# Holding GpSimd's subtractions back behind VectorE's one-hot and penalty tiles

## Chip, cores and metric

The kernel runs on one core of a Trainium2 chip. The metric is the device time of one execution in microseconds (us); lower is better. Times in rows are us from the start of the span unless marked ns.

## What is computed

Clustered attention, followed by two gated layers. For each of 16 heads (2 batches of 8 heads; 768 tokens, 64 channels) every query and every key is assigned to one of 16 centroids; a query sees only the keys of its own cluster.

```python
q_assign = np.argmax(np.einsum('bhsd,hcd->bhsc', q_n, c_n), axis=-1)
k_assign = np.argmax(np.einsum('bhsd,hcd->bhsc', k_n, c_n), axis=-1)
mask = q_assign[:, :, :, None] == k_assign[:, :, None, :]
scores = np.where(mask, scale * np.matmul(q, k.transpose(0, 1, 3, 2)), -1e9)
attn = softmax(scores); x = np.matmul(attn, v)
# then, on 1536 tokens of 512 channels:
# x -> rms norm -> (silu(x @ w_gate) * (x @ w_val)) @ w_out -> (s * relu(x @ w_in)**2 + b) @ w_out2
```

## The kernel before, in words

The attention takes roughly the first third of the span, the two layers the rest. Every engine walks through the heads with the same function `main(h, p, x)`: h from -3 to 3 as straight code, then a loop with four heads in its body for h = 4 to 11 (two passes), then h = 12 to 15 as straight code. Work of three heads is mixed in one step: h is attended to, n = h + 1 gets its row maxima, and a = h + 2 gets its clusters. The order on each engine is written out by hand.

TensorE goes through 12 units u of a head. A unit has the score matmuls (L908, L909), the six matmuls with the values of the unit three earlier (L845, closed by L852 twice per head), and, by the table MAX_UNITS, none to two maxima matmuls of head n (L893). These write two PSUM banks in turn, so that a maxima matmul w waits until VectorE has reduced number w - 2. Unit 9 has one small transpose (L880), which is used below as a mark that passes once in each head; unit 10 has the cluster matmuls (L868).

VectorE goes through 24 slots of a head. MAX_SLOTS says where it reduces the maxima (L631, m_half): slots 1, 2, 4, 7, 11 and on. For head a it turns the cluster scores (L641) and takes their maxima (L643), cl_max; GpSimd subtracts them (L390, cl_d); VectorE weights the result (L650) and reduces it again (L653, cl_wmax), GpSimd subtracts again (L396, cl_d). In slot 6 VectorE makes two tiles of 128 x 192 from cl_d: q_hot (L682, one-hot of the query) and k_pen (L684, the penalty of the key), each a comparison of one SBUF tile. In slot 7 it turns both into rows_t (L689, L691). The semaphore cl_dve counts these steps, 8 to a head: 5 after q_hot, 6 after k_pen, 8 after the second transpose.

GpSimd has, beside the two small subtractions for head a, two large ones for head n: k_lo (L409) and then qy (L411), the remainders of K and Q after ScalarE's rounding. Each reads two SBUF tiles of 64 x 768. They start when the small subtractions are issued and done (cl_pool), when the scores of the head before are through (scored) and when the rounded tiles are there (rounded_x).

SyncE issues all transfers in order. In main it waits for qy (semaphore rest) and issues three copies for head n (L290, L290, L291), then a row of zeros (L297), then, after cl_dve has reached 8, four copies of rows_t for head a (L300), then the row of maxima (L306) and the loads of a later head. The first maxima matmul of head n needs all four rows copies of n, which were issued one head earlier.

Of the kernel before, what the change touches and what calls it, by code (L numbers as in the profile page):

```python
# [26 lines left out]
def at(h, per, k):  # L27

    return h * per + k


def wait(eng, sem, value):
    if not isinstance(value, int) or value > 0:
        eng.wait_ge(sem, value)


def attention_and_mlps(nc, qk, q_k, v, cent, w1, w2, rms_g, s_in, b_in, out):
# [27 lines left out]
    with ExitStack() as ctx:  # L65
# [3 lines left out]
        def sem(name):  # L69
            return ctx.enter_context(nc.semaphore(name))  # L70
# [70 lines left out]
        cen_head_set, assigned, cl_dve, cl_pool = (sem(n) for n in ("cen_head_set", "assigned", "cl_dve", "cl_pool"))  # L141
# [76 lines left out]
        N_CLD, N_CLP, N_ROWS, N_REST, N_QKY, N_MD, N_M, N_FB = 8, 2, 5 * DMA, 1, 3 * DMA, 3, DMA, 6  # L218
# [4 lines left out]
        def heads(eng, main):  # L223


            for h in range(-3, NX):
                main(h, h % 2, h % NX)
            with eng.Fori(1, BH // NX - 1) as i:
                for x in range(NX):
                    main(i * NX + x, x % 2, x)  # L230
            for h in range(BH - NX, BH):
                main(h, h % 2, h % NX)

        def live(h):

            return not isinstance(h, int) or 0 <= h < BH
# [111 lines left out]
        @block.gpsimd  # L348
        def _(pool):
            g = nc.gpsimd  # L350
            g.memset(ident[:], 0.0).then_inc(const, 1)
            g.memset(ones[:], 1.0).then_inc(const, 1)
            g.memset(hi_lo_rows[:], 1.0).then_inc(const, 1)
            g.memset(cen_all[:], 0.0).then_inc(const, 1)
            for c in range(NCL):
                last = g.memset(ramp[:, c:c + 1], float(NCL - c))
            last.then_inc(const, 1)
            g.memset(zero_row[:], 0.0).then_inc(const, 1)
            pool.wait_ge(const, 6)
            g.affine_select(out=ident[:], in_=ident[:], compare_op=ALU.not_equal, fill=1.0, base=0,  # L360
                            pattern=[[-1, P]], channel_multiplier=1).then_inc(const, 1)

            g.affine_select(out=hi_lo_rows[:, 0:1], in_=hi_lo_rows[:, 0:1], compare_op=ALU.is_gt, fill=0.0,
                            base=64 + NCL, pattern=[[0, 1]], channel_multiplier=-1).then_inc(const, 1)
            g.affine_select(out=hi_lo_rows[:, 1:2], in_=hi_lo_rows[:, 1:2], compare_op=ALU.is_ge, fill=0.0,
                            base=-(64 + NCL), pattern=[[0, 1]], channel_multiplier=1).then_inc(const, 1)
            g.memset(m_row[:], 0.0).then_inc(const, 1)

            def pad(half):

                t = qkx_all[:, half * NX * S:(half + 1) * NX * S].bitcast(F32)
                g.memset(t[96:128], 0.0).then_inc(padded, 1)
                pool.wait_ge(padded, 2 * half + 1)
                g.memset(t[96:97].rearrange("o (i s t) -> o i s t", i=NX // 2, s=2)[:, :, 1, :], -1.0).then_inc(padded, 1)
                pool.wait_ge(padded, 2 * half + 2)

            pool.wait_ge(const, N_CONST)
            pad(0)
            pool.wait_ge(const_dve, 1)

            def main(h, p, x):
                n, a = h + 1, h + 2
                if isinstance(h, int) and h == -1:

                    pool.wait_ge(cl_pool, N_CLP)
                    pad(1)
                if live(a):

                    pool.wait_ge(cl_dve, at(a, N_CLD, 2))
                    g.tensor_tensor(cl_d[:].rearrange("p j s c -> p (j s) c"),  # L390
                                    cl_t[:].rearrange("p j (s c) -> p (j s) c", c=NCL),
                                    cl_max[:].unsqueeze(2).broadcast_to([P, 2 * KT, NCL]),
                                    ALU.subtract).then_inc(cl_pool, 1)

                    pool.wait_ge(cl_dve, at(a, N_CLD, 4))
                    g.tensor_tensor(cl_d[:].rearrange("p j s c -> p (j s) c"),  # L396
                                    cl_w[:].rearrange("p j s c -> p (j s) c"),
                                    cl_wmax[:].unsqueeze(2).broadcast_to([P, 2 * KT, NCL]),
                                    ALU.subtract).then_inc(cl_pool, 1)
                if live(n):  # L400


                    wait(pool, rest, at(n, N_REST, 0))
                    wait(pool, scored, at(h, U, 0))
                    wait(pool, cl_pool, at(a, N_CLP, 2) if live(a) else 0)
                    wait(pool, qky_in, at(n, N_QKY, 0))
                    pool.wait_ge(rounded_x, at(n, 2, 2))
                    y = (x + 1) % NX
                    g.tensor_tensor(k_lo[:], raw_qk[1 - p][0:D, 1, :], kx[y][0:D, :].bitcast(F32),  # L409
                                    ALU.subtract).then_inc(low, 1)  # L410
                    g.tensor_tensor(qy[1 - p][0:D, :], raw_qk[1 - p][0:D, 0, :], qx[y][0:D, :].bitcast(F32),  # L411
                                    ALU.subtract).then_inc(rest, 1)
                    pool.wait_ge(low, at(n, 1, 1))
                    pool.wait_ge(rest, at(n, N_REST, 1))

            heads(pool, main)


# [666 lines left out]
```

## Time and profile before

| | us |
|---|---|
| median of 3 runs | 901.86 |
| lowest and highest run | 899.17, 906.8 |
| profiled execution: its own time is its span | 914.6 |
| TensorE busy | 869.6 (95%) |
| VectorE busy | 584.1 (64%) |
| ScalarE busy | 325.4 (36%) |
| GpSimd busy | 85.3 (9%) |

The profiled execution took 12.7 us more than the median of the runs. Busy TensorE is not TensorE at its peak: where its clock is granted at half, the same matmul counts twice as long.

### The profile page before, as it was taken

The numbers are of one execution on the slowest core, as the hardware profiler recorded it, in microseconds if no ns is written. First come the engines' busy times: TensorE is split into PE (matmuls) and PEld (weight loads), VectorE is DVE, ScalarE is ACT, GpSimd is POOL, SyncE is SP. The second block draws the span as 40 slices with busy tenths as digits, with TensorE's granted clock in tenths as the row PEclk, the third lists the DMA queues.
The fourth block names the chain that finished last, engine by engine and source line by source line (L and its number), as shares of the span: only waits on it lengthen the run. The fifth ranks groups of instructions, "written<-read, shape, count | busy, mean of one in ns | idle before, by whom it ended". The sixth has DMA issues, their size and how long they took to land.

```text
span 914.6 us, 14656 instructions
## 1 busy us (share of the span) xinstructions
PE 869.6 (95%) x4497; PEld 746.6 (82%) x4497; DVE 584.1 (64%) x1150; ACT 325.4 (36%) x576; POOL 85.3 (9%) x97
## 2 busy tenths in 40 slices
PE   1799999989999999999999999999999999999997
PEld 0589889879899897888788888887888888878886
DVE  5865665766878766544676665555866654557664
ACT  2233333443544455222333342223433332233332
POOL 5322222222322200000000000000000000000000
PEclk9986776997999999999999999999999999999999
DMA  5643333453454221232222343222223333222221
GB/s 132 157 93 78 80 79 79 85 116 78 87 104 88 52 79 45 94 103 80 70 93 93 121 155 113 82 79 69 92 100 111 136 125 103 92 67 95 92 92 57
DMA packets 72951, 85.58 MB, mean 94 GB/s; under 512 B 43632, under 2 KB 43728, under 8 KB 72912
## 3 DMA queue, kind: packets, MB, share of 16 engines
q1 hardware_dynamic: 72912, 85.13, 33.3%
q8 instruction: 17, 0.28, 0.1%
q14 instruction: 22, 0.18, 0.1%
HBM read 69.27 MB, written 3.15 MB: 79 GB/s over the span
## 4 chain that ended last, share of the span: by engine, by line
PE 88%; DVE 5%; issue 5%; ACT 0%; DVEq 0%; POOL 0%; DMA 0%; SPq 0%; ACTq 0%; POOLq 0%
PE psum L845 13%; PE psum L963 7%; PE psum L969 7%; PE psum L964 7%; PE psum L893 5%; PE psum L981 5%; PE psum L998 5%; PE psum L982 5%; PE psum L987 5%; PE psum L999 5%; PE psum L1003 5%; PE psum L908 4%; PE psum L909 4%; PE psum L942 3%; PE psum L947 3%
## 5 line engine op out<-in xcount | busy, mean ns | idle before, releaser
L845 PEld LDWEIGHTS psum<-v_rows,p_all 128*128 128x128 f32 x1152 | 172.8, 213 | 5.6 <-issue 3.7
L845 PE MATMUL psum<-v_rows,p_all 128*128 128x65 f32 x1152 | 168.9, 288 | 0.0
L480 ACT ACTIVATE p_all<-psum 128x384 f32<-128x384 f32 x192 | 93.8, 488 | 183.7 <-PE psum L909 182.2
L631 DVE TENSOR_REDUCE m_half<-psum 128x1 f32<-128x384 f32 x192 | 100.7, 552 | 61.9 <-PE psum L893 56.5
L963 PE MATMUL psum<-qkx,wi_hi 128*128 128x512 f32 x288 | 112.5, 391 | 0.0
L964 PE MATMUL psum<-qkx,wi_lo 128*128 128x512 f32 x288 | 112.1, 389 | 0.0
L763 DVE TENSOR_TENSOR raw_a<-gated,psum 128x512 f32<-128x512 f32 x36 | 24.8, 688 | 124.5 <-ACT gated L520 124.5
L893 PE MATMUL psum<-qkx 128*128 128x384 f32 x192 | 77.4, 461 | 26.9 <-DVE m_half L631 17.3
L451 ACT ACTIVATE wo_hi<-wo_raw 128x512 fp32r<-128x512 f32 x84 | 53.1, 632 | 107.2 <-PE psum L1003 67.4
L789 DVE TENSOR_TENSOR raw_a<-gated 128x512 f32<-128x512 f32 x48 | 33.2, 692 | 71.6 <-ACT gated L542 71.6
L908 PE MATMUL psum<-qkx 128*128 128x384 f32 x192 | 78.9, 411 | 0.0
L520 ACT ACTIVATE gated<-psum 128x512 f32<-128x512 f32 x36 | 21.6, 600 | 159.3 <-PE psum L969 159.3
L594 DVE TENSOR_TENSOR wi_lo<-wi_raw,wi_hi 128x512 fp32r<-128x512 f32 (+1 forms) x84 | 76.7, 914 | 2.1 <-ACT wi_hi L444 2.1
L969 PE MATMUL psum<-qkx,wi_hi 128*128 128x512 f32 x288 | 77.0, 389 | 0.0
L981 PE MATMUL psum<-y_hi,wi_hi 128*128 128x512 f32 x192 | 75.4, 393 | 0.3
L998 PE MATMUL psum<-wo_hi,h_hi 128*128 128x512 f32 x192 | 75.1, 391 | 0.0
L982 PE MATMUL psum<-y_hi,wi_lo 128*128 128x512 f32 x192 | 74.8, 390 | 0.0
L999 PE MATMUL psum<-wo_lo,h_hi 128*128 128x512 f32 x192 | 74.8, 389 | 0.0
L909 PE MATMUL psum<-qy,ky 128*128 128x384 f32 x192 | 71.0, 370 | 0.0
L893 PEld LDWEIGHTS psum<-qkx 128*128 128x128 f32 x192 | 38.1, 224 | 37.4 <-DVE m_half L631 27.0
L444 ACT ACTIVATE wi_hi<-wi_raw 128x512 fp32r<-128x512 f32 (+1 forms) x84 | 67.8, 807 | 2.1 <-DMA wi_raw<-w_dram 2.0
L963 PEld LDWEIGHTS psum<-qkx,wi_hi 128*128 128x128 f32 x288 | 54.1, 188 | 12.1 <-ACT qkx L511 1.0
(113 smaller groups left out, 1385.0 us busy)
## 6 DMA issues: line engine op xcount, KB each, us to landing
wo_raw<-w_dram SPq DMA_DIRECT2D x84, 256.0 KB, 3.1
wi_raw<-w_dram SPq DMA_DIRECT2D x36, 512.0 KB, 3.6
wi_raw<-w_dram SPq DMA_DIRECT2D x48, 256.0 KB, 2.7
raw_a<-qk_dram SPq DMA_DIRECT2D x16, 384.0 KB, 4.7
raw_qk<-q_k_dram SPq DMA_DIRECT2D x16, 384.0 KB, 4.5
v_rows<-v_dram SPq DMA_DIRECT2D x16, 192.0 KB, 4.5
qkx<-rows_t SPq DMA_DIRECT2D x64, 48.0 KB, 2.1
qy<-qkx SPq DMA_DIRECT2D x16, 192.0 KB, 2.5
```

The lines of the kernel that those rows point to most:

```text
L631: d.tensor_reduce(m_half[:, t // 2, t % 2:t % 2 + 1], ps_max[t % NM], AX.X, ALU.max).then_inc(max_taken, 1)
L845: last = t.matmul(ps_pv[e][:, j, 0:VW], p_all[u % NP_][:, q], v_rows[x][:, kt, :], start=(kt == 0 and j == 0), stop=False, skip_group_chec ...
L893: t.matmul(ps_max[w % NM], qx[(x + 1) % NX][:, P * j:P * j + P], kx[(x + 1) % NX][:, HALF * f:HALF * f + HALF], start=True, stop=True).the ...
L908: t.matmul(ps_scores[u % NS], kx[x][:, k], qx[x][:, q], start=True, stop=False)
L909: t.matmul(ps_scores[u % NS], ky[p][:, k], qy[p][:, q], start=False, stop=True).then_inc(scored, 1)
L963: t.matmul(bank, wi_hi[par][:, q], x_hi[:, c, :], start=(c == 0), stop=False)
L964: t.matmul(bank, wi_lo[par][:, q], x_hi[:, c, :], start=False, stop=False)
L969: last = t.matmul(bank, wi_hi[par][:, q], x_lo[:, c, :], start=False, stop=(c == DT - 1))
L981: t.matmul(psum[:, par, :], wi_hi[par][:, q], y_hi[:, c, :], start=(c == 0), stop=False)
L982: t.matmul(psum[:, par, :], wi_lo[par][:, q], y_hi[:, c, :], start=False, stop=False)
L998: t.matmul(psum[:, 4 + r, :], h_hi[par][:, q], wo_hi[par][:], start=first, stop=False)
L999: t.matmul(psum[:, 4 + r, :], h_hi[par][:, q], wo_lo[par][:], start=False, stop=False)
```

## The change

GpSimd gets one wait more in each head that has a head a = h + 2 (all but the last two): before k_lo it waits until VectorE has written q_hot and k_pen of head a. Nothing else is changed.

```diff
@@ -404,6 +404,8 @@
                     wait(pool, scored, at(h, U, 0))
                     wait(pool, cl_pool, at(a, N_CLP, 2) if live(a) else 0)
                     wait(pool, qky_in, at(n, N_QKY, 0))
+                    if live(a):
+                        pool.wait_ge(cl_dve, at(a, N_CLD, 6))
                     pool.wait_ge(rounded_x, at(n, 2, 2))
                     y = (x + 1) % NX
                     g.tensor_tensor(k_lo[:], raw_qk[1 - p][0:D, 1, :], kx[y][0:D, :].bitcast(F32),
```

## Rows read from the trace of the kernel before

**Rows 1.** Page, part 2: TensorE's granted clock in 40 slices of the span.
```profile
PEclk9986776997999999999999999999999999999999
```
**Rows 2.** Windows: stretch, its length, busy us (count) per engine, granted clock, DMA.
```profile
60.60:84.50 23.90, 23.88 (x101) 22.57 (x100) 10.65 (x29) 5.67 (x12) 3.91 (x4) 0.50 0.31 67
...
204.00:217.60 13.60, 11.56 (x45) 11.38 (x46) 6.70 (x19) 3.62 (x7) 4.17 (x3) 0.50 0.28 56
```
**Rows 3.** Tiles q_hot and k_pen: duration ns min/median/max, first and last start us.
```profile
L682 DVE TENSOR_SCALAR q_hot<-cl_d x16: 249/260/2795, 11.9 to 297.1; 128x192 f32<-128x192 f32 x16
...
L684 DVE TENSOR_SCALAR k_pen<-cl_d x16: 246/1861/1895, 14.6 to 298.6; 128x192 f32<-128x192 f32 x16
```
**Rows 4.** Timeline, head 1: start us, us, engine, line, operation.
```profile
54.73 0.56 DVE L631 TENSOR_REDUCE m_half<-psum 128x1 f32<-128x384 f32 x1 [0.71 <-PE psum L893]
54.83 1.81 POOL L409 TENSOR_TENSOR k_lo<-raw_qk,qkx 64x768 f32<-64x768 f32 x1 [0.22 <-issue]
...
55.21 1.56 DVE L682 TENSOR_SCALAR q_hot<-cl_d 128x192 f32<-128x192 f32 x1
...
56.68 1.86 DVE L684 TENSOR_SCALAR k_pen<-cl_d 128x192 f32<-128x192 f32 x1
56.99 0.42 PE L893 MATMUL psum<-qkx 128*128 128x384 f32 x1
...
59.07 0.44 PE L893 MATMUL psum<-qkx 128*128 128x384 f32 x1 [1.65 <-DVE m_half L631]
```
**Rows 5.** Timeline, head 9, from its one-hot tile to the next head's first maxima matmul.
```profile
228.48 0.25 DVE L682 TENSOR_SCALAR q_hot<-cl_d 128x192 f32<-128x192 f32 x1
228.56 1.86 POOL L409 TENSOR_TENSOR k_lo<-raw_qk,qkx 64x768 f32<-64x768 f32 x1 [0.22 <-PE psum L909]
228.65 1.90 DVE L684 TENSOR_SCALAR k_pen<-cl_d 128x192 f32<-128x192 f32 x1
...
232.24 0.52 SPq L290 DMA_DIRECT2D qy<-qkx  x1
...
234.81 2.75 SPq L300 DMA_DIRECT2D qkx<-rows_t  x4
...
242.34 0.60 PE L893 MATMUL psum<-qkx 128*128 128x384 f32 x2
```
**Rows 6.** Timeline, head 8: the second pass of the loop begins.
```profile
205.43 1.02 DVE L631 TENSOR_REDUCE m_half<-psum 128x1 f32<-128x384 f32 x2 [4.78 <-issue]
...
207.91 0.25 DVE L684 TENSOR_SCALAR k_pen<-cl_d 128x192 f32<-128x192 f32 x1
207.94 1.90 POOL L409 TENSOR_TENSOR k_lo<-raw_qk,qkx 64x768 f32<-64x768 f32 x1 [0.24 <-PE psum L909]
```
**Rows 7.** Timeline: the mark in unit 9 of heads 0, 7, 8, 12, 13 and 14.
```profile
48.50 0.27 PE L880 MATMUL psum<-ident,m_row 128*32 128x128 f32 x1
...
196.26 0.27 PE L880 MATMUL psum<-ident,m_row 128*32 128x128 f32 x1
...
221.76 0.27 PE L880 MATMUL psum<-ident,m_row 128*32 128x128 f32 x1
...
290.43 0.27 PE L880 MATMUL psum<-ident,m_row 128*32 128x128 f32 x1
...
310.16 0.27 PE L880 MATMUL psum<-ident,m_row 128*32 128x128 f32 x1
...
325.91 0.27 PE L880 MATMUL psum<-ident,m_row 128*32 128x128 f32 x1
```
**Rows 8.** Chain of waits, head 9: the cluster matmuls and the value matmuls behind them.
```profile
240.24 0.46 PE psum L868 x8
240.70 0.81 PE psum L845 x6
...
241.92 0.61 PE psum L845 x6
```
**Rows 9.** Tile rows_t: its transfers, from issue to landing.
```profile
DMA to landing us min/median/max: 2.0/2.1/3.4
```

## The prediction

> **What bounds the kernel now.** I read the slices of the page first. TensorE is busy nearly throughout, so the question is how fast it is allowed to run and where it is held. The row of its granted clock answers the first half: it is near full from the eleventh slice on, and so in the whole of the two layers, and dips in slices 3 to 7 and in slice 10 [rows 1]. Windows cut at the dips show what they are: stretches in which the clock is granted at 0.50, that is at 1.2 of 2.4 GHz. There are five; the first and the fourth lasted 23.9 and 13.6 us. In the first, TensorE is full of work and does it at half speed [rows 2].
>
> Then I looked at what TensorE did before a dip, in the timeline. In head 1 it is starved. GpSimd starts k_lo at 54.83 while VectorE is busy with a reduction; q_hot comes next and takes 1.56 us, until k_lo is about done; k_pen meets qy and takes 1.86 us. The next reduction of maxima stands behind both on VectorE, and with it the maxima matmul that waits for its bank: two such matmuls start at 56.99 and 59.07, 2.08 us apart, 1.65 of it idle [rows 4]. The clock falls 1.5 us later [rows 2]. Heads 3, 4 and 13 show the same pair of long tiles with a dip behind it: four of the five. The fifth has another cause: at the second pass of the loop VectorE waits 4.78 us for its instructions [rows 6].
>
> The durations of the two tiles over all heads say the same: k_pen takes 0.246 us at best and 1.861 at the median, q_hot 0.249 and 0.260, up to 2.795 [rows 3]. The work is equal in every head, so what is above 0.25 us is waiting on GpSimd. Head 8 is the control: there k_pen started just before k_lo and took 0.25 us, and k_lo 1.90 [rows 6]. Head 9 is the common case: q_hot 0.25 us, then k_lo starts, and k_pen takes 1.90 [rows 5].
>
> So two kinds of loss hang on one collision. A single hold (k_pen alone) costs TensorE a little in a head; a double hold (q_hot and k_pen) starves it long enough that its clock is halved for most of a head or more.
>
> **What the change does.** It adds one wait to GpSimd, in front of k_lo. Behind it in GpSimd's queue stand k_lo, qy and then the first subtraction of the next head, which is wanted some 14 us later; nothing else. In head 9 VectorE would run q_hot at 228.48 and k_pen at 228.65 for 0.25 us, to 228.90; with 0.2 us for the release (k_lo has 0.22 idle before it now), k_lo starts at about 229.1 instead of 228.56: 0.5 us later [rows 5]. In head 1, q_hot at 55.21 and k_pen about 0.17 later end at 55.65, k_lo starts at 55.85: 1.0 us later than now [rows 4].
>
> What goes, head by head, by the mark in unit 9 [rows 7]. First the period that is left when VectorE is not held. From head 13 to head 14 it is 325.91 - 310.16 = 15.75 us, and head 14 has no q_hot and k_pen; it also lacks the cluster matmuls, 0.46 us in the chain, and with them the slow start of the value matmuls behind (0.81 against 0.61) [rows 8]: 15.75 + 0.46 + 0.20 = 16.4. From the other side: heads 9 to 12, all of the single kind, take (290.43 - 221.76) / 4 = 17.17 us each. The two long gaps of TensorE there add up to something under a microsecond, which would give 16.2 to 16.3. I take 16.3.
>
> - Heads 1 to 7: (196.26 - 48.50) = 147.8 us for seven, against 7 x 16.3 = 114.1: 33.7 us go. Three double holds and their half clock make most of it.
> - Head 8: 221.76 - 196.26 = 25.5 us. Its instruction wait and its dip do not come from the collision; nothing goes.
> - Heads 9 to 12: 68.7 against 65.2: 3.5 us.
> - Head 13, a double hold: 310.16 - 290.43 = 19.7 against 16.3: 3.4 us.
> - Head 0, a single hold: 0.9 us, as in heads 9 to 12.
>
> Sum 41.5 us. For the heads before 0 I count nothing; bounds there are a loss of the 0.5 us by which k_lo moves and a gain of the 1.6 us by which k_pen shrinks. The two layers have no GpSimd work and stay.
>
> What hides the later k_lo and qy. SyncE issues the copies of qy first, then those of rows_t. The last of the four rows copies is issued by 234.81 + 2.75 = 237.56 and lands 2.1 us later at the median, 3.4 at most [rows 9]: 239.7, at most 241.0. The next head's first maxima matmul, which needs them, is at 242.34 [rows 5], and will come 0.9 us sooner: 241.4. Shifted by 0.5 us the rows are there at 240.2, 1.2 us ahead; with the slowest landing 0.1 us late. In heads like head 1 the shift is 1.0 us and some 0.7 us are left. This is what is late next, so the cost of the wait lies between nothing and about 0.3 us in each of 14 heads, 4 us. I take nothing, by the median landing.
>
> Is the reverse collision dearer? k_lo of head 8 ran into k_pen's tail and took 1.90 us [rows 6] against 1.81 in head 1 [rows 4], so GpSimd loses some 0.1 us when it comes second. The Trainium skill (SBUF — State Buffer, Who interferes with whom) has a rule that could speak against the change: whichever of the two engines starts first holds the shared ports for its whole instruction, and the other is blocked, also where VectorE reads two SBUF tiles. By it, subtractions that start later might block something further down VectorE's list. In head 9 the tiles that VectorE reads under k_lo and qy after the move are a PSUM bank or one tile for a transpose, so by the rule too the sum stays where it is; no run so far shows what a longer shift would meet.
>
> **To the median.** The execution of the profile took 914.6 us, so its successor comes out at 914.6 - 41.5 = 873.1. The three runs have a median 12.7 lower. If the runs had less half clock than the profiled execution, that part cannot be gained a second time, and the new time is near 873 for both; if the profile adds to every execution alike, the same 41.5 comes off 901.86: 860.4. Nothing in the trace separates the two. I take the middle, 867 us.
>
> **Rivals.**
> - The dips stay. The holds go, but the clock falls for another reason, which the holds only accompany. For it: the fifth dip has no hold before it. Against it: that dip has its own 4.78 us gap, and the single holds of heads 6, 7 and 9 to 12 are followed by no dip, so shorter gaps should be followed by none. Then only the starving goes: 0.9 us in some ten heads and about 2 in four, 17 us in the profiled execution with nothing for the dips, and less if new dips come: 901.86 - 10 to 17 = 885 to 892.
> - Slower: the rows come late. The mechanism is SyncE's order, rows_t behind qy, and its place the first maxima matmul of every head. The margin is 1.2 us. If GpSimd's start moves not by 0.5 but by more than 3 us (a release through VectorE that comes only after the reductions behind k_pen, say), TensorE is starved for 1.8 us in every head, which is what stood before the dips [rows 4]. Heads 9 to 13, which now take (310.16 - 221.76) / 5 = 17.7 us each [rows 7], would then take the 21.1 us (147.8 / 7) of heads 1 to 7: 5 x 3.4 = 17 us more than now, about 919. It decides from a shift of about 3 us; against it, the semaphore count asked for is that of k_pen itself, and the shifts worked out are 0.5 and 1.0.
> - The change doesn't do what it says: the holds come from something other than k_lo and qy, and the tiles stay long: 902. Against it stands head 8.
>
> **How the numbers follow.** The forecast, holds and four dips gone, has a chance of 0.87; its own range is 853 (860.4 and the dip of head 8 shorter as well, 7 us) to 881 (873.1, 4 us of late rows and 4 of a longer dip in head 8). Dips stay: 0.07. Rows late: 0.03. Tiles stay long: 0.03. Measurement tells a difference of about 1% from none, here 9 us. Faster by over 1% takes in the forecast and most of the dips case: 0.92; within 1%: 0.05; slower 0.03. The range goes from 853 to 885, the near end of the dips case.
>
> **What would show it.** Right: k_pen and q_hot at 0.25 us in every head but the first ones; k_lo starting 0.2 us after k_pen; marks 16.3 us apart; one dip of the clock, at the second pass of the loop. Wrong: dips in heads 1 to 7 without a long tile before them; idle time of the first maxima matmul that ends with the landing of rows_t; other VectorE tiles grown under k_lo and qy.

## The result, and the profile after

The changed kernel takes 871.97 us (median of four runs, 871.39 to 874.69) against 904.33 us for the kernel before (four runs, 899.17 to 912.05). The ratio is 0.9663, with a 95% interval of 0.9602 to 0.9723: faster by 3.4%. Ratios here and below compare the faster runs of the two kernels with each other, so that they are not quite the quotients of the medians. Its profiled execution has a span of 870.6 us and took 872.28 us; the span before was 914.6, so 44.0 us went.

The page of the changed kernel, part 2, has one dip of TensorE's clock left, in the ninth slice, where there were six low slices [rows 1]:

```profile
PEclk9999999979999999999999999999999999999999
```

The tiles q_hot and k_pen of the changed kernel: duration in ns as min/median/max, first and last start.

```profile
L684 DVE TENSOR_SCALAR q_hot<-cl_d x16: 249/250/2796, 11.9 to 256.8; 128x192 f32<-128x192 f32 x16
...
L686 DVE TENSOR_SCALAR k_pen<-cl_d x16: 251/253/1511, 14.6 to 257.0; 128x192 f32<-128x192 f32 x16
```

The median of k_pen fell from 1861 to 253 ns [rows 3]. The maxima that remain belong to the very first head, where GpSimd's clearing of a padding area runs beside the tiles; the change doesn't touch that.

Head 1 of the changed kernel, in the timeline, answers to [rows 4]:

```profile
54.28 0.25 DVE L684 TENSOR_SCALAR q_hot<-cl_d 128x192 f32<-128x192 f32 x1
54.45 0.25 DVE L686 TENSOR_SCALAR k_pen<-cl_d 128x192 f32<-128x192 f32 x1
54.62 0.55 DVE L633 TENSOR_REDUCE m_half<-psum 128x1 f32<-128x384 f32 x1
54.96 1.83 POOL L411 TENSOR_TENSOR k_lo<-raw_qk,qkx 64x768 f32<-64x768 f32 x1 [1.27 <-DVE k_pen L686]
...
56.07 0.60 PE L895 MATMUL psum<-qkx 128*128 128x384 f32 x2
```

The reduction that stood 3.3 us behind q_hot (in the timeline of the kernel before, the line below) now starts 0.34 us after it, k_lo follows k_pen's end by 0.26 us, and the two maxima matmuls that were 2.08 us apart are issued back to back (x2 in one row).

```profile
58.47 0.55 DVE L631 TENSOR_REDUCE m_half<-psum 128x1 f32<-128x384 f32 x1
```

The mark in unit 9 of heads 0, 7, 8, 12, 13 and 14, in the timeline of the changed kernel, answers to [rows 7]:

```profile
47.57 0.27 PE L882 MATMUL psum<-ident,m_row 128*32 128x128 f32 x1
...
159.75 0.27 PE L882 MATMUL psum<-ident,m_row 128*32 128x128 f32 x1
...
186.11 0.27 PE L882 MATMUL psum<-ident,m_row 128*32 128x128 f32 x1
...
250.10 0.27 PE L882 MATMUL psum<-ident,m_row 128*32 128x128 f32 x1
...
266.12 0.27 PE L882 MATMUL psum<-ident,m_row 128*32 128x128 f32 x1
...
281.86 0.27 PE L882 MATMUL psum<-ident,m_row 128*32 128x128 f32 x1
```

Heads 1 to 7 take 112.2 us (147.8 before), head 8 26.4 (25.5), heads 9 to 12 64.0 (68.7), head 13 16.0 (19.7), head 14 15.7 (15.8), and the mark of head 0 comes 0.9 us sooner. These differences add up to 44.0 us, all that the span has lost; the two layers behind have not changed.

The ninth slice is the second pass of the loop. The timeline has VectorE's wait in front of a reduction, and the window behind it the clock at 0.53 (columns as in [rows 2]):

```profile
168.59 1.02 DVE L633 TENSOR_REDUCE m_half<-psum 128x1 f32<-128x384 f32 x2 [4.46 <-issue]
```
```profile
169.60:184.00 14.40, 14.37 (x62) 14.33 (x61) 6.93 (x20) 4.61 (x9) 4.11 (x3) 0.53 0.28 55
```

### The profile page after: what moved, and what is told of

Read it like the earlier page. It is cut to its first block, busy times and chain, and to the rows that moved or that the text cites. A ratio compares the mean times of both kernels' runs of the same rounds, so it can differ in the third digit from the quotient of the medians.

```text
span 870.6 us, 14669 instructions
## 1 busy us (share of the span) xinstructions
PE 836.3 (96%) x4497; PEld 720.1 (83%) x4497; DVE 558.0 (64%) x1150; ACT 325.3 (37%) x576; POOL 84.9 (10%) x97
## 4 chain that ended last, share of the span: by engine, by line
PE 93%; issue 1%; DVE 1%; SPq 1%; POOL 0%; ACT 0%; DMA 0%; DVEq 0%; ACTq 0%
PE psum L847 14%; PE psum L965 8%; PE psum L971 8%; PE psum L966 8%; PE psum L983 5%; PE psum L1000 5%; PE psum L984 5%; PE psum L989 5%; PE psum L1001 5%; PE psum L1005 5%; PE psum L895 5%; PE psum L910 5%; PE psum L911 4%; PE psum L944 4%; PE psum L945 4%; PE psum L949 4%
## 5 line engine op out<-in xcount | busy, mean ns | idle before, releaser
L847 PEld LDWEIGHTS psum<-v_rows,p_all 128*128 128x128 f32 x1152 | 156.9, 196 | 4.8 <-issue 4.0
L847 PE MATMUL psum<-v_rows,p_all 128*128 128x65 f32 x1152 | 155.1, 272 | 0.0
L895 PE MATMUL psum<-qkx 128*128 128x384 f32 x192 | 67.3, 417 | 17.2 <-DMA qkx<-rows_t 11.6
L522 ACT ACTIVATE gated<-psum 128x512 f32<-128x512 f32 x36 | 21.6, 600 | 159.3 <-PE psum L971 159.3
L910 PE MATMUL psum<-qkx 128*128 128x384 f32 x192 | 73.8, 384 | 0.0
L911 PE MATMUL psum<-qy,ky 128*128 128x384 f32 x192 | 66.5, 347 | 0.0
L544 ACT ACTIVATE gated<-psum 128x512 f32<-128x512 f32 x48 | 28.8, 599 | 96.3 <-PE psum L989 96.3
```

The lines of the kernel that those rows point to most:

```text
L847: last = t.matmul(ps_pv[e][:, j, 0:VW], p_all[u % NP_][:, q], v_rows[x][:, kt, :], start=(kt == 0 and j == 0), stop=False, skip_group_chec ...
L895: t.matmul(ps_max[w % NM], qx[(x + 1) % NX][:, P * j:P * j + P], kx[(x + 1) % NX][:, HALF * f:HALF * f + HALF], start=True, stop=True).the ...
L910: t.matmul(ps_scores[u % NS], kx[x][:, k], qx[x][:, q], start=True, stop=False)
L911: t.matmul(ps_scores[u % NS], ky[p][:, k], qy[p][:, q], start=False, stop=True).then_inc(scored, 1)
```

## The experiments

Each is an edit of the changed kernel unless it says otherwise. The kernel before was run beside each group; its medians there lay between 901.85 and 912.64 us, its single runs between 899.13 and 925.12. Ratios are to it.

**Which operation holds which.** Waiting for q_hot alone:

```diff
-                        pool.wait_ge(cl_dve, at(a, N_CLD, 6))
+                        pool.wait_ge(cl_dve, at(a, N_CLD, 5))
```

> GpSimd waits for q_hot alone (count 5 in place of 6). Theory A: the operation that starts first holds the other; k_pen starts 0.17 us after q_hot, before GpSimd can be released (0.2 us after q_hot's end), so k_pen too takes 0.25 us in every head: 871 to 875 us, one dip of the clock. Rival: k_lo holds k_pen although it starts after it; then k_pen takes 1.9 us in 14 heads, 1.2 us of TensorE each: about 888 us, still one dip.

Measured: 871.42 us (868.61 to 873.43), ratio 0.9637 (0.957 to 0.9703). The tile k_pen of this kernel:

```profile
L686 DVE TENSOR_SCALAR k_pen<-cl_d x16: 251/253/1512, 14.6 to 253.4; 128x192 f32<-128x192 f32 x16
```

It is as short as with the full wait. In straight code this decides nothing, since the two don't meet: in head 3 k_pen ends at 86.87 us and k_lo starts at 86.96. In the loop they meet; head 5:

```profile
118.60 0.25 DVE L686 TENSOR_SCALAR k_pen<-cl_d 128x192 f32<-128x192 f32 x1
118.76 1.82 POOL L411 TENSOR_TENSOR k_lo<-raw_qk,qkx 64x768 f32<-64x768 f32 x1 [0.47 <-DVE q_hot L684]
```

k_lo starts 0.09 us before k_pen ends and doesn't hold it. In head 8 of the kernel before it started only 0.03 us behind k_pen and did not hold it either [rows 6]. Theory A holds here: the operation that starts second pays. The Trainium skill states the same (SBUF — State Buffer, Who interferes with whom: "Issue order, not op shape, decides who blocks"). The runs agree with it: k_pen takes 1.9 us where GpSimd came first, 0.25 us where it came second.

**No wait, and almost no subtraction.**

```diff
-                    if live(a):
-                        pool.wait_ge(cl_dve, at(a, N_CLD, 6))
...
-                    g.tensor_tensor(k_lo[:], raw_qk[1 - p][0:D, 1, :], kx[y][0:D, :].bitcast(F32),
+                    g.tensor_tensor(k_lo[:, 0:32], raw_qk[1 - p][0:D, 1, 0:32], kx[y][0:D, 0:32].bitcast(F32),
...
-                    g.tensor_tensor(qy[1 - p][0:D, :], raw_qk[1 - p][0:D, 0, :], qx[y][0:D, :].bitcast(F32),
+                    g.tensor_tensor(qy[1 - p][0:D, 0:32], raw_qk[1 - p][0:D, 0, 0:32], qx[y][0:D, 0:32].bitcast(F32),
```

> No wait, but k_lo and qy work on 32 of 768 columns (the rest of the remainders is left out and stays zero), so GpSimd starts as early as before and is done at once. Theory A: q_hot and k_pen 0.25 us, marks 16.0 apart, one dip, 870 to 874 us: the wait itself costs nothing. If the later transfers behind the wait cost something, this kernel is faster than the changed one by up to 0.3 us in each of 14 heads, 867 us. Rival (the tiles are held by something other than these two subtractions): tiles stay long, 895 us or more.

Measured: 865.78 us (865.55 to 866.21), ratio 0.9566 (0.9502 to 0.963). The tile k_pen:

```profile
L689 DVE TENSOR_SCALAR k_pen<-cl_d x16: 247/308/1511, 14.5 to 251.5; 128x192 f32<-128x192 f32 x16
```

(Both tiles are cleared once at the start, so that the rest of them is zero.) So the holds came from these two subtractions: with GpSimd starting as early as before but done at once, the tiles are short and the marks 16.0 us apart. It is 6 us faster than the changed kernel and lies below both figures expected. In the traces 2.0 us of it lie in head 0, whose mark comes at 45.59 instead of 47.57; 3.4 us in head 8, where this run's dip was 6.8 us long and the changed kernel's 13.7 (in e1, with a wait, it is 6.8 as well); 0.4 us in head 14, which has no wait in either kernel. In the heads between, the wait costs nothing.

**The wait in some heads alone.** First in the loop (heads 4 to 11), then in straight code (heads up to 3, 12 and 13):

```diff
-                    if live(a):
+                    if not isinstance(a, int):
```

> The wait stands only in heads 4 to 11. Theory A (the double holds of heads 1, 3 and 13 starve TensorE and its clock falls): those three heads have both tiles long and a dip behind them; marks of heads 0 to 3 lie 22 to 23.5 us apart, heads 5 to 7 at 16.0: 885 to 902 us. Rival B (the gain came from moving the transfers of qy, ky and rows_t, not from the holds): the eight heads of the loop keep more than half of the gain and no dip stands behind a long tile: under 885 us.

Measured: 893.74 us (888.31 to 909.33), ratio 0.9876 (0.9783 to 0.9969). Heads 1, 2 and 3 take 21.1, 21.4 and 18.4 us, heads 4 to 7 16.0, head 13 21.0; dips of 6.8 us stand behind the double holds of heads 1, 2 and 13, and none behind that of head 3. Windows of heads 1 and 2, and the second maxima matmul of head 3, which idled as long as those before a dip:

```profile
60.00:66.80 6.80, 6.80 (x28) 6.80 (x28) 3.48 (x9) 1.33 (x3) 0.00 (x0) 0.50 0.54 104
80.50:87.30 6.80, 6.79 (x27) 6.79 (x28) 4.13 (x12) 1.17 (x3) 0.00 (x0) 0.50 0.60 119
```
```profile
101.56 0.44 PE L895 MATMUL psum<-qkx 128*128 128x384 f32 x1 [1.65 <-DVE m_half L633]
```

Roughly a third of the gain (1.2 of 3.4%, with a wide interval) is left, though most heads wait. The heads were shorter than expected, since the dips were.

```diff
-                    if live(a):
+                    if isinstance(a, int) and live(a):
```

> The wait stands only in heads up to 3 and 12, 13. Theory A: heads 1, 3 and 13 have no dip; in the loop k_pen is held in seven heads, 1.2 us each without a dip (marks 17.2 apart), and head 4 has a double hold with one dip (6 to 13 us): 886 to 894 us, or 881 if head 4 has a single hold. Rival B (dips come at these places of the program, whatever is held): dips in heads 1 to 5 as before, 895 us or more.

Measured: 884.03 us (883.24 to 891.11), ratio 0.9792 (0.9704 to 0.988). That is 2 us under the range expected for a double hold in head 4. Heads 1 to 3 take 16.0 us without a dip. The marks of heads 3 to 5 in the timeline:

```profile
95.03 0.27 PE L882 MATMUL psum<-ident,m_row 128*32 128x128 f32 x1
116.59 0.27 PE L882 MATMUL psum<-ident,m_row 128*32 128x128 f32 x1
133.79 0.27 PE L882 MATMUL psum<-ident,m_row 128*32 128x128 f32 x1
```

Head 4 has a double hold (q_hot 1.58 us, k_pen 1.86) with a dip of 6.8 us: 21.6 us. Heads 5 to 7 and 9 to 11 have a single hold and no dip: 17.2 us. Against 16.0 that is the clean price of a single hold, 1.2 us, and of a double hold with a dip of 6.8 us, 5.6 us (5.0 to 5.4 in the run above; its head 3, without a dip, 2.4).

**Is it the collision or the starving?** Reductions of a constant tile behind k_pen, on VectorE alone, in heads 1 and 3; four or eight of them:

```diff
                                     ALU.is_lt, ALU.mult).then_inc(cl_dve, 1)
+                    if isinstance(h, int) and h in (1, 3):
+                        for f in range(8):
+                            d.tensor_reduce(filler[:, 8 * (h // 2) + f:8 * (h // 2) + f + 1], cen_all[:].rearrange("p h c -> p (h c)"), AX.X,
+                                            ALU.max).then_inc(filled, 1)
```

> The changed kernel; in heads 1 and 3 alone VectorE does four reductions of a constant tile of 128 x 256 behind k_pen, about 1.3 us, as long as a single hold but without GpSimd in it. Theory A: those two heads take 1 us more each, no dip: 872 to 877 us.

Measured: 878.61 us (two runs, 875.96 and 881.26), ratio 0.968 (0.9489 to 0.9871). In the profiled execution, the shorter one, heads 1 and 3 take 16.8 and 16.7 us and have no dip. The median lies 1.6 us above the range expected; the longer run has no trace.

> The same with eight such reductions, about 2.7 us, near a double hold. Theory A (starving alone makes the dip): heads 1 and 3 take 20 to 22 us with a dip of the clock behind each: 879 to 886 us. Rival (the dip needs the collision of VectorE and GpSimd itself): no dip, 2.5 us more in each of the two heads, 875 to 878 us.

Measured: 888.41 us (884.6 and 892.22), ratio 0.9788 (0.9582 to 0.9994); that is above the range of either theory, so the time alone settles little. The timeline of the shorter run does:

```profile
54.74 2.70 DVE L692 TENSOR_REDUCE filler<-cen_all 128x1 f32<-128x256 f32 x8
...
57.96 0.69 PE L901 MATMUL psum<-qkx 128*128 128x384 f32 x1 [1.34 <-DVE m_half L635]
...
91.37 2.70 DVE L692 TENSOR_REDUCE filler<-cen_all 128x1 f32<-128x256 f32 x8
...
94.58 0.44 PE L901 MATMUL psum<-qkx 128*128 128x384 f32 x1 [1.34 <-DVE m_half L635]
```

Both heads starve TensorE for the same 1.34 us. GpSimd has no part in it: k_lo runs beside the reductions at its usual 1.8 us, and they take 2.70 us in both heads. Behind the first gap, the matmul takes 0.69 us, and the window shows the clock at half:

```profile
57.80:64.60 6.80, 6.64 (x27) 6.64 (x27) 4.26 (x13) 1.03 (x3) 0.88 (x1) 0.51 0.54 111
```

Behind the second the clock stays up. Head 1 takes 20.6 us, head 3 18.0. So starving alone can halve the clock: the rival falls. My own theory was too strict, though: the same gap did it once and not the next time. The starving by itself costs 2.0 us, the dip of 6.8 us another 2.6. With four reductions TensorE had no such gap, and no dip.

**How late may GpSimd be?** Three later releases: both turned tiles, the fifth and the sixth reduction of maxima.

```diff
-                        pool.wait_ge(cl_dve, at(a, N_CLD, 6))
+                        pool.wait_ge(cl_dve, at(a, N_CLD, 8))
```

> GpSimd waits for both turned tiles (count 8 in place of 6), 1.1 us later than in the changed kernel. Theory A (the transfers behind qy have a margin of 1.8 us at the median landing of 2.1 us): hidden in the heads, up to 1.1 us in the opening: 872 to 876 us, marks 16.0 apart. Rival (no margin): 14 heads of 17.1 us, 886 us.

Measured: 876.65 us (871.14 and 882.16), ratio 0.9733 (0.9627 to 0.9839); the median is 0.6 us above the range expected, and the longer run has no trace. In head 1 k_lo starts 1.7 us behind q_hot, where it is 0.7 in the changed kernel: 1.0 us later. In the profiled run the mark of head 0 comes 1.3 us later, head 2 is 0.5 us longer and head 4 0.1; the others keep their 16.0 us, apart from the loop's head 8. The transfers are hidden, with little to spare.

```diff
-                        pool.wait_ge(cl_dve, at(a, N_CLD, 6))
+                        pool.wait_ge(max_taken, at(n, U, 5))
```

> GpSimd waits for VectorE's fifth reduction of maxima, 2.5 us later than in the changed kernel. Theory A: the rows land 0.7 us late, marks 16.7 us apart, the wait of the first maxima matmul ends with their landing; a gap that short makes no dip: 876 to 890 us. Rival (margin larger than 2.5 us): 872 to 874 us. Rival (any gap of TensorE halves its clock): 920 us or more.

Measured: 891.83 us (nine runs, 882.54 to 900.98), ratio 0.9826 (0.9781 to 0.9871), just outside the range expected. k_lo starts 3.1 us behind q_hot in head 1, 2.4 us later than in the changed kernel. The first maxima matmul waits for the rows in nearly every head; at the end of head 0:

```profile
52.29 0.61 PE L895 MATMUL psum<-qkx 128*128 128x384 f32 x2 [0.61 <-DMA qkx<-rows_t]
```

Marks are mostly 16.9 us apart, 0.9 more than in the changed kernel, for 0.6 us of waiting. But the claim that gaps so short make no dip failed once, in head 6. There a second gap stood close behind the first, for the row of maxima:

```profile
137.45 0.60 PE L895 MATMUL psum<-qkx 128*128 128x384 f32 x2 [0.64 <-DMA qkx<-rows_t]
...
138.56 0.66 PE L910 MATMUL psum<-qkx 128*128 128x384 f32 x1 [0.50 <-DMA qkx<-m_row_t]
```
```profile
138.80:159.30 20.50, 20.50 (x84) 20.50 (x85) 8.19 (x23) 5.68 (x12) 4.09 (x3) 0.51 0.38 81
```

The clock stayed at half for 20.5 us, and head 6 took 27.2 us. The single gaps of the other heads, up to 1.28 us long, had no dip behind them.

```diff
-                        pool.wait_ge(cl_dve, at(a, N_CLD, 6))
+                        pool.wait_ge(max_taken, at(n, U, 6))
```

> GpSimd waits for the sixth reduction, 3.8 us later than in the changed kernel. Theory A: the rows land 2 us late in every head, a gap as long as a double hold makes, so marks lie 18 us apart and dips stand behind the gaps: 920 to 960 us, slower than the kernel before. Rival (late transfers cost their own length only and make no dip): 14 times 2 us, 895 to 905 us.

Measured: 938.35 us (938.24 and 938.46), ratio 1.0418 (1.0393 to 1.0443): slower than the kernel before. The first late head in the timeline, the window behind it, and the clock in the page:

```profile
55.16 0.73 PE L895 MATMUL psum<-qkx 128*128 128x384 f32 x2 [1.80 <-DMA qkx<-rows_t]
```
```profile
55.20:75.70 20.50, 20.50 (x82) 20.37 (x83) 8.34 (x22) 5.59 (x11) 4.11 (x3) 0.51 0.35 79
```
```profile
PEclk9968697886877989999999999999999999999999
```

A head with a gap and a dip takes 24 to 29 us (20.7 to 20.9 where the dip was only 6.8 us long); while TensorE is slow the rows are in time again, so that the next head often takes 16.0 and the one after it falls in once more. This is the rival on the slower side, brought about by a later release: its mechanism is real and its place was named rightly, but at 919 us it was priced too low. The change stays 1.0 to 1.8 us (2.4 - 0.6) short of the first idling.

**The dip that is left.** All heads as straight code, on every engine:

```diff
-            for h in range(-3, NX):
+            for h in range(-3, BH):
                 main(h, h % 2, h % NX)
-            with eng.Fori(1, BH // NX - 1) as i:
-                for x in range(NX):
-                    main(i * NX + x, x % 2, x)
-            for h in range(BH - NX, BH):
-                main(h, h % 2, h % NX)
```

> The changed kernel with all heads as straight code on every engine, no loop over heads. Theory A (the one dip left has its cause in VectorE's wait for instructions at the loop's second pass): no wait of 4.5 us and no dip, head 8 at 16.0 us in place of 26.4: 858 to 863 us. Rival (straight code waits for instructions as well): several waits of some us with dips behind them, 865 to 880 us.

Measured: 862.06 us (861.82 to 862.46), ratio 0.9572 (0.9554 to 0.9591). Head 8 takes 16.0 us, the wait of 4.5 us in front of a reduction is gone, and the page has no low slice:

```profile
PEclk9999999999999999999999999999999999999999
```

That VectorE waits for its instructions there is a reading: the profile names nothing that ended the wait, and it is gone with the loop. The loop's second pass cost 10.4 us in the changed kernel (26.4 - 16.0) and, by its marks, 9.5 in the one before.

The same without the wait, that is the kernel before in straight code:

```diff
-                    if live(a):
-                        pool.wait_ge(cl_dve, at(a, N_CLD, 6))
```

> All heads as straight code, without the wait. In straight code of the kernel before, GpSimd is ahead of VectorE's q_hot (double hold) while in the loop it came after it (single hold). Theory A: double holds in all heads 1 to 13, each starving TensorE, with dips behind most: 21 to 23 us a head, 925 to 960 us, slower than the kernel before although its loop wait is gone. Rival (the collision costs what it costs in the loop): 13 heads of 17.2 us, 878 us.

Measured: 938.34 us (923.13 to 949.31), ratio 1.0235 (1.0011 to 1.0459). The tiles:

```profile
L677 DVE TENSOR_SCALAR q_hot<-cl_d x16: 260/1556/2797, 11.9 to 319.3; 128x192 f32<-128x192 f32 x16
```
```profile
L679 DVE TENSOR_SCALAR k_pen<-cl_d x16: 247/1858/1870, 14.6 to 320.4; 128x192 f32<-128x192 f32 x16
```

Now the median of q_hot is 1.56 us too: the double hold is the rule in straight code, heads take 18 to 29 us, and the same unrolling that gains 10 us with the wait makes the kernel before slower, though the interval only just leaves out 1. In straight code the one wait is worth 76 us by the medians (938.34 - 862.06), and 61 by the shortest run without it.

**The best version.** Straight code, the wait, and SyncE issuing the rows ahead of the copies behind qy (the block moves up, and its wait for the turned tiles to the block's head):

```diff
+                if live(a):
...
+                    wait(sp, cl_dve, at(a, N_CLD, 8))
+                    sp.dma_start(qx[z][96:97, :].bitcast(F32), zero_row[:]).then_inc(rows_in, DMA)
+                    for g in range(NG):
...
                 if live(n):
...
-                if live(a):
...
-                    sp.dma_start(qx[z][96:97, :].bitcast(F32), zero_row[:]).then_inc(rows_in, DMA)
-                    wait(sp, cl_dve, at(a, N_CLD, 8))
-                    for g in range(NG):
...
```

> All heads as straight code, with the wait, and SyncE issues the row of zeros and the four copies of rows_t ahead of the three copies behind qy. Theory A: in the opening the first maxima of head 1 no longer wait for their rows (2.35 us in the changed kernel, of which the copies behind qy give back some); the heads stay at 16.0 us: 860 to 861.5 us against 862.06 for straight code alone. If the copies of qy and ky now come late, the scores of each head wait and it is slower: over 864 us.

Measured: 860.99 us (860.54 to 861.41), ratio 0.9492 (0.9383 to 0.96). The mark of head 0 comes at 45.95 us instead of 47.12, and all other heads are as before. The two versions ran in different groups, but their runs don't overlap: 861.82 was the fastest of straight code alone. The rows then no longer stand behind qy.

## Why the prediction was right, and where it was off

The measured 871.97 us lies in the range, and the mechanism is the one forecast: two GpSimd subtractions hold VectorE's tiles, VectorE starves TensorE, and TensorE's clock falls behind the longer gaps. Cutting the subtractions (e4) and changing the order (the change itself, e1) show the first link, the filler the second and, in one head of two, the third; e2 and e3 show that it happens head by head where the wait is missing. Four of the five dips went, those named. With that the rival by which the dips have another cause falls, and e4 rules out the one by which something else holds the tiles.

- **The step to the median.** The prediction had 873.1 us for the span of a successor of the profiled execution, and that span is 870.6: 2.5 us less, by the sizes below. Where it failed is the middle between 873 and 860: the runs of the kernel before did have less half clock than its profile, so that the new time is 872 for both. The granted clocks of its later runs say so: 0.978 to 0.983 in the runs of 899 to 902 us, 0.959 to 0.962 in those of 915 to 917, 0.959 in the profile. This was one of the two readings given; the row that would have told them apart, runs of one kernel scattering by tens of us because dips come and go, was there only in part, in the spread of 899.17 to 906.8. Besides, 914.6 is a span, and a run takes 1.7 us more than its span (872.28 against 870.6), so that the profiled execution lay some 14.4 us above the median and not 12.7.
- **The period without a hold.** I took 16.3 us, and it is 16.0. Head 14, from which I built it up by adding the cluster matmuls, has a loss of its own, and it is the same collision on another tile. Head 14 has no q_hot, but k_lo starts there just before VectorE's tile fallback, which is computed from several SBUF tiles; it takes 1.74 us, and 0.28 in the heads before. In the timeline of the changed kernel, heads 13 and 14:

```profile
252.94 0.28 DVE L678 SCALAR_TENSOR_TENSOR fallback<-vs_lo,no_key_rows,fb_part 32x65 fp32r<-32x65 f32 x1
...
268.75 1.87 POOL L411 TENSOR_TENSOR k_lo<-raw_qk,qkx 64x768 f32<-64x768 f32 x1 [7.64 <-PE psum L911]
...
268.97 1.74 DVE L678 SCALAR_TENSOR_TENSOR fallback<-vs_lo,no_key_rows,fb_part 32x65 fp32r<-32x65 f32 x1
```

  The kernel before has the same 1.74 us there, and with the subtractions cut (e4) it is 0.37 and head 14 takes 15.3 us in place of 15.7. So the sign that the prediction had named, another VectorE tile grown under k_lo, was in its own trace, in the head that it took as free of holds; the change puts no wait there and leaves this hold standing. The chain of the changed kernel shows what TensorE loses by it, in head 14 and, for comparison, a pair of maxima matmuls that waits for nothing:

```profile
271.43 0.36 PE psum L895
271.79 0.03 issue
271.82 0.44 PE psum L895
...
274.57 0.40 PE psum L895 x2
```

  0.36 + 0.03 + 0.44 is 0.4 us more than 0.40. With 16.0 a single hold is 1.2 us, not 0.9, and the heads 1 to 7, 9 to 13 give 44.0 instead of 40.6.
- **Head 8.** Expected to stay at 25.5; it took 26.4, and 22.8 in e1. Its dip varies in length from run to run (6.8 or 13.7 us in these two), the wait in front of it does not go.
- **The opening.** I counted nothing between a loss of 0.5 and a gain of 1.6 us. Both were larger: the mark of head -1 comes 1.7 us sooner (31.4 for 33.1), then the first maxima matmul of head 1 waits for rows that stand behind qy, and starts at 34.84 us, against 34.77 in the kernel before. That this term came out at nothing is luck: the two cancel. The 0.9 us by which the mark of head 0 comes sooner are those of its own hold (12.7 us from that matmul to the mark, 13.7 before).

```profile
30.53 2.83 SPq L300 DMA_DIRECT2D qkx<-rows_t  x4
...
34.84 0.50 PEld L895 LDWEIGHTS psum<-qkx 128*128 128x128 f32 x2 [2.35 <-DMA qkx<-rows_t]
```

- **The margin of the rows.** Estimated at 0.7 to 1.2 us from the landing times. A shift of 1.0 us more (e5) was hidden in nearly all heads, one of 2.4 us (e6) left TensorE idle for some 0.6 in most: it is 1.0 to 1.8 us. In a fast head of the changed kernel nothing was lost.
- **What makes a dip.** The prediction had the long gaps make dips and the short ones none. The long ones usually do: in the profiled executions, leaving out the loop's second pass, TensorE had 32 gaps of 1.3 to 2.5 us while its clock was up, and a dip stood behind 28 of them. Of 16 gaps of 0.5 to 1.3 us three did, and none of these stood alone: the pair in e6, and one in e7 close behind a gap of 1.9. The rule is a tendency; in the kernel before it fitted all heads.

## What to carry to other kernels

When an instruction of one engine takes many times its best time in some heads and not in others, look at what the neighbouring engine started just before it: here one wait on an engine with time to spare, which reverses the order of two starts, was worth 3.4%, and 8% in straight code. Price such a hold by what stands behind the held instruction: 1.6 us on VectorE were 1.2 us of TensorE, but 2.9 us were 2.4 us plus, mostly, a stretch at half clock. And an unrolled loop can uncover a collision that the loop had kept apart: in the loop of the kernel before k_lo started 0.06 us behind q_hot, and in straight code 0.38 us ahead of it. Last, a wait cures the head that it stands in: the hold of fallback in head 14, 0.4 us of TensorE, is still there in the best version.

## What was not expected of the hardware

TensorE's clock fell behind gaps far shorter than the stretch that it then stayed at half: 1.34 us of idling were followed by 6.8 us at 1.2 GHz, two gaps of 0.64 and 0.50 us by 20.5 us, although TensorE was busy nearly without a break in them (6.64 of 6.80 us, 20.50 of 20.50). The same gap in the same program does it or doesn't, and the lengths lay between 3.4 us (kernel before, head 13) and 41 (e11, 293.9 to 334.8 us). The scatter of the kernel before goes with this: its runs had a mean granted clock of 0.983 at 899.13 us, 0.970 at 909.01 and 0.949 at 925.12. Straight code with the wait, in which no gap of 0.5 us is left in the heads behind the opening, has 0.998 to 1.000 and repeats within 0.7 us. What decides in a single case was not found out.
